# Head-0 numerators of the attention stage as three products of rounded halves, with a new order of work in the pairs

**Profiler page.** How to read it: one execution, slowest core, us unless ns; L and a number is a source line. 1 busy time by engine, 2 the same in 40 slices (tenths; PEclk the granted TensorE clock), 3 DMA queues, 4 the chain that set the end, 5 groups by cost and what they waited for, 6 DMA issues and landing times.

```text
span 958.1 us, 14653 instructions
## 1 busy us (share of the span) xinstructions
PE 953.4 (100%) x5796; PEld 892.4 (93%) x5796; DVE 561.3 (59%) x581; ACT 453.1 (47%) x618; POOL 91.9 (10%) x68
## 2 busy tenths in 40 slices
PE   9999999999999999999999999999999999999998
PEld 9999999998999999999999999999999999999997
DVE  5888889867787544355435486756644344433232
ACT  5666688765445433234423365453633234333332
POOL 2222287710000000000000000000000000000000
PEclk9999999999999999999999999999999999999999
DMA  5222233373676755363536137575777363555411
GB/s 176 82 82 79 73 81 82 123 316 115 263 259 254 292 222 223 141 240 132 233 139 246 67 153 276 223 271 218 287 286 290 139 238 133 234 201 227 165 45 66
DMA packets 46035, 176.57 MB, mean 184 GB/s; under 512 B 23456, under 2 KB 24096, under 8 KB 33696
## 3 DMA queue, kind: packets, MB, share of 16 engines
q1 hardware_dynamic: 45840, 175.65, 49.6%
q10 hardware_dynamic: 144, 0.20, 0.1%
HBM read 124.98 MB, written 50.86 MB: 184 GB/s over the span
## 4 chain that ended last, share of the span: by engine, by line
PE 99%; DVE 0%; ACT 0%; issue 0%; ACTq 0%; POOL 0%; POOLq 0%
PE out_ps L1220 42%; PE up_ps L1193 37%; PE qn_ps L1162 6%; PE kv_ps L1135 6%; PE proj_ps L1065 5%; PE qn_ps L1151 2%; PE kv_ps L1138 1%; PE qn_ps L1272 0%; PE kv_ps L1119 0%; DVE g_lo L931 0%; PE proj_ps L1101 0%; DVE row_max L793 0%; DVE u L796 0%; ACT k_phi L540 0%; DVE h_up L958 0%
## 5 line engine op out<-in xcount | busy, mean ns | idle before, releaser
L1220 PE MATMUL out_ps<-g_hi,d_ring 128*128 128x512 f32 (+1 forms) x1536 | 378.2, 336 | 0.1
L1193 PE MATMUL up_ps<-xo_hi,w_ring 128*128 128x384 f32 x1344 | 359.1, 336 | 0.0
L1220 PEld LDWEIGHTS out_ps<-g_hi,d_ring 128*128 128x128 f32 x1536 | 268.5, 189 | 30.3 <-DVE g_lo L931 0.4
L1220 PE MATMUL out_ps<-g_lo,d_ring 128*128 128x512 f32 (+1 forms) x768 | 257.9, 336 | 0.0
L1193 PEld LDWEIGHTS up_ps<-xo_hi,w_ring 128*128 128x128 f32 x1344 | 245.1, 188 | 1.7 <-issue 1.3
L1193 PE MATMUL up_ps<-xo_lo,w_ring 128*128 128x384 f32 x672 | 225.3, 335 | 0.0
L1220 PEld LDWEIGHTS out_ps<-g_lo,d_ring 128*128 128x128 f32 x768 | 145.4, 189 | 15.2
L637 ACT ACTIVATE taps<-up_ps 128x384 f32<-128x384 f32 x144 | 69.7, 484 | 120.0 <-PE up_ps L1193 119.8
L1193 PEld LDWEIGHTS up_ps<-xo_lo,w_ring 128*128 128x128 f32 x672 | 126.1, 188 | 0.1
L958 DVE TENSOR_TENSOR h_up<-taps,up_ps 128x384 f32<-128x384 f32 x48 | 26.6, 554 | 163.8 <-PE up_ps L1193 163.8
L931 DVE TENSOR_TENSOR g_lo<-t_up,g_hi 128x1536 fp32r<-128x1536 f32 x48 | 84.4, 1759 | 50.9 <-ACT g_hi L630 50.9
(11 more groups left out here) (100 smaller groups left out, 943.5 us busy)
## 6 DMA issues: line engine op xcount, KB each, us to landing
w_ring<-up_split SPq DMA_DIRECT2D x32, 1792.0 KB, 7.6
d_ring<-down_split SPq DMA_DIRECT2D x32, 1024.0 KB, 9.4
up_split<-w_ring SPq DMA_DIRECT2D x16, 1792.0 KB, 6.7
down_split<-d_ring SPq DMA_DIRECT2D x16, 1024.0 KB, 8.8
qk_raw<-qk SPq DMA_DIRECT2D x31, 320.0 KB, 3.0
w_raw<-w_up SPq DMA_DIRECT2D x16, 512.0 KB, 8.6
d_raw<-w_down SPq DMA_DIRECT2D x16, 512.0 KB, 6.8
v_ones<-v SPq DMA_DIRECT2D x16, 320.0 KB, 3.6
```

What stands on the lines that cost most here:

```text
L1193: last = nc.tensor.matmul(up_ps[:, bank, 0:HALF], w_ring[:, q % RING, s, cols], o[:, b, k, :], start=(first and m == 0), stop=(m == 5), sk ...
L1220: last = nc.tensor.matmul(out_ps[:, at:at + piece.stop - piece.start], d_ring[:, q % RING, s, r, cols], g[:, q % 2, r, piece], start=(i == ...
```

**Starting point.**

| | us |
|---|---|
| median of 3 runs | 959.55 (959.49 to 959.75) |
| the profiled execution | 959.9 |
| its span in the profile | 958.1 |
| PE / PE weight load busy | 953.4 / 892.4 |
| DVE busy | 561.3 |
| ACT busy | 453.1 |
| POOL busy | 91.9 |

**Task.**

```python
def phi(x):
    proj = np.einsum('bhsd,df->bhsf', x, w_phi)              # 64 -> 128 features
    proj = proj - np.max(np.abs(proj), axis=-1, keepdims=True)
    return np.concatenate([np.exp(proj), np.exp(-proj)], axis=-1)
q_p, k_p = phi(q), phi(k)
kv = np.einsum('bhsf,bhsd->bhfd', k_p, v)
z = np.sum(k_p, axis=2)
num = np.einsum('bhsf,bhfd->bhsd', q_p, kv)
den = np.einsum('bhsf,bhf->bhs', q_p, z)[..., None] + 1e-06
attn = num / den
# then h = x @ w_in, an activation, g @ w_out, twice
```

**Modification.** In pairs 1 to 14 the numerators of head 0 are no longer two float32 products for each of two column halves. `q_high` (ScalarE) and `q_low` (GpSimd) split the query features, `keep_kv` (VectorE) and `kv_low` (GpSimd) split the key-value sums, and TensorE does three products in place of each float32 one. The second half of the key-value sums, `key_values(p - 1, 1)`, runs one pair later, between the transpose of head 1 and the projection of the queries; head 1's numerators now come before head 0's. The keys' maximum is taken in two steps.

```diff
+            def kv_low(p):
+                pool.wait_ge(kv_hi_ok, p)
+                nc.gpsimd.tensor_tensor(kv_lo[:, :, :, :], kv[:, :, 0:2, :], kv_hi[:, :, :, :].bitcast(F32), ALU.subtract
+                                        ).then_inc(kv_lo_ok, 1)
+            def q_low(p):
+                for sign in range(2):
+                    pool.wait_ge(qT_hi_ok, 2 * p + sign - 1)
+                    nc.gpsimd.tensor_tensor(qT_lo[:, sign, :], qT_phi[:, sign, 0:seq],
+                                            qT_hi[:, sign, :].bitcast(F32), ALU.subtract).then_inc(qT_lo_ok, 1)
...
+            with pool.Fori(2, X_PREP) as p:
+                q_low(p - 1)
                 split_lo(p + 1, 0)
+                kv_low(p - 1)
                 split_lo(p + 1, 1)
             for p in range(X_PREP, last_pair):
+                q_low(p - 1)
                 split_lo(p + 1, 0)
+                kv_low(p - 1)
                 at = p - X_PREP
                 if at == 0:
                     first_x_sums()
...
                 split_lo(p + 1, 1)
+            q_low(last_pair - 1)
+            kv_low(last_pair - 1)
...
+            def q_high(p):
+                act.wait_ge(qT_phi_ok, 2 * p + 1)
+                for sign in range(2):
+                    nc.scalar.activation(qT_hi[:, sign, :], qT_phi[:, sign, 0:seq], ACT.Copy).then_inc(qT_hi_ok, 1)
...
-            def pair(p, prepare=0):
+            def pair(p, prepare=0, rounded=False):
+                if rounded:
+                    q_high(p - 1)
+                split_hi(p + 1, 0)
                 q_features(p - 1, 1)
-                split_hi(p + 1, 0)
...
                 k_features(p)
-                keep_num(p - 1, 0)
-                keep_num(p - 1, 1)
                 split_hi(p + 1, 1)
+                if used(p - 1):
+                    keep_num(p - 1, 1)
+                    keep_num(p - 1, 0)
+                else:
+                    keep_num(0, 0)
+                    keep_num(0, 1)
                 q_features(p, 0)
...
+            def subtract_key_max(p):
+                proj = groups_of(proj_ps)
+                for some, ready, n, done in ((slice(0, tiles), half_proj_ok, p, half_max_ok),
+                                             (slice(tiles, groups), proj_ok, 2 * p + 1, max_ok)):
+                    dve.wait_ge(ready, n)
+                    nc.vector.tensor_reduce(row_max[:, 0, some], proj[:, some, :], AX_X, ALU.max, apply_absolute_value=True
+                                            ).then_inc(done, 1)
...
+                if rounded:
+                    dve.wait_ge(kv_sb_ok, 2 * (p + 1))
+                    nc.vector.tensor_copy(kv_hi[:, :, :, :], kv[:, :, 0:2, :]).then_inc(kv_hi_ok, 1)
...
-            def pair(p, final=False):
-                subtract_max(p, 0)
+            def pair(p, final=False, rounded=False):
+                subtract_key_max(p)
                 if used(p - 1):
+                    keep_kv(p - 1, rounded)
+                    invert(p - 2, 1)
                     normalise(p - 2)
                 subtract_max(p, 1)
                 invert(p - 1, 0)
-                keep_kv(p)
-                if not final:
-                    invert(p - 1, 1)
+                if final:
+                    keep_kv(p)
...
+            def rounded_numerators(p):
+                pe.wait_ge(kv_lo_ok, p)
+                pe.wait_ge(qT_lo_ok, 2 * p)
+                for half in range(2):
+                    cols = slice(half * n_half, (half + 1) * n_half)
+                    last = product(nums(0)[:, half, :],
+                                   [(kv_hi[:, sign, :, :].rearrange("p a c -> p (a c)"),
+                                     kv_lo[:, sign, :, :].rearrange("p a c -> p (a c)"),
+                                     qT_hi[:, sign, cols], qT_lo[:, sign, cols]) for sign in range(2)])
+                last.then_inc(num_ok, 1)
...
-            def pair(p, final=False):
+            def pair(p, final=False, rounded=False):
                 project(p, 0)
                 transpose_q(p - 1, 1)
-                numerators(p - 1, 0)
+                key_values(p - 1, 1)
+                project(p, 1)
                 numerators(p - 1, 1)
-                project(p, 1)
+                if rounded:
+                    rounded_numerators(p - 1)
+                else:
+                    numerators(p - 1, 0)
                 key_values(p, 0)
-                key_values(p, 1)
-                if not final:
+                if final:
+                    key_values(p, 1)
+                else:
                     transpose_q(p, 0)
```

More of the change, by code:

```diff
@@ L151, in build @@
             qT_phi = sb("qT_phi", [P, 2, groups * P])
+            qT_hi = sb("qT_hi", [P, 2, seq], F32R)
+            qT_lo = sb("qT_lo", [P, 2, seq], F32R)
+            kv_hi = sb("kv_hi", [P, 2, 2, head_dim], F32R)
+            kv_lo = sb("kv_lo", [P, 2, 2, head_dim], F32R)
             words = 6 * seq_cols + (2 * tiles + 2) * kv_cols + 6 * feat + groups * (2 + 5 * feat)
+            words += 4 * seq + 8 * head_dim
             sb("to_last_slot", [P, 2 * d_model + 3 * HALF + 14 * block_cols + 8 * d_model - words])
@@ L203, in build @@
         proj_ok = sem("proj_ok")
+        half_proj_ok = sem("half_proj_ok")
+        half_max_ok = sem("half_max_ok")
         max_ok = sem("max_ok")
@@ L209, in build @@
         qT_phi_ok = sem("qT_phi_ok")
+        qT_hi_ok = sem("qT_hi_ok")
+        qT_lo_ok = sem("qT_lo_ok")
+        kv_hi_ok = sem("kv_hi_ok")
+        kv_lo_ok = sem("kv_lo_ok")
         num_ok = sem("num_ok")
@@ L340, in load_raw_down @@
                     sp.wait_ge(qk_lo_ok, 2 * n_pairs - 1)
+                    sp.wait_ge(num_ok, 2 * last_pair)
                 else:
@@ L387, in _ @@
                 load_qk(p, 0)
+                load_qk(p, 1)
                 load_v(p - 1)
-                load_qk(p, 1)
             load_raw_up(2)
@@ L483, in _ @@
             split_lo(1, 1)
-            with pool.Fori(1, X_PREP) as p:
+            split_lo(2, 0)
+            split_lo(2, 1)
+            with pool.Fori(2, X_PREP) as p:
+                q_low(p - 1)
                 split_lo(p + 1, 0)
+                kv_low(p - 1)
                 split_lo(p + 1, 1)
             for p in range(X_PREP, last_pair):
+                q_low(p - 1)
                 split_lo(p + 1, 0)
+                kv_low(p - 1)
                 at = p - X_PREP
@@ L555, in keep_num @@
                     act.wait_ge(xT_ok, p)
-                act.wait_ge(num_ok, 2 * p + h + 1)
+                act.wait_ge(num_ok, 2 * p + 2 - h if used(p) else h + 1)
                 rows = rows_of(h)
@@ L690, in _ @@
             with act.Fori(2, X_PREP + 1) as p:
-                pair(p)
+                pair(p, rounded=True)
             for p in range(X_PREP + 1, last_pair):
-                pair(p, p - X_PREP)
+                pair(p, p - X_PREP, rounded=True)
+            q_high(last_pair - 1)
             q_features(last_pair - 1, 1)
             k_features(last_pair)
+            keep_num(last_pair - 1, 1)
             keep_num(last_pair - 1, 0)
-            keep_num(last_pair - 1, 1)
             w_split(2, 0)
@@ L817, in subtract_max @@
                                         ALU.subtract).then_inc(u_ok, 1)
+            def subtract_key_max(p):
[5 more added lines that the diff above has]
+                                            ).then_inc(done, 1)
+                dve.wait_ge(half_max_ok, p)
+                dve.wait_ge(max_ok, 2 * p + 1)
+                dve.wait_ge(qT_ok, 2 * p)
+                nc.vector.tensor_tensor(u[:, :, :], proj, row_max[:, 0, :].unsqueeze(2).to_broadcast([P, groups, feat]),
+                                        ALU.subtract).then_inc(u_ok, 1)
             def invert(p, half):
@@ L840, in normalise_last, with keep_kv @@
                 nc.vector.tensor_tensor(rows, rows, last_den, ALU.mult).then_inc(xT_ok, 1)
-            def keep_kv(p):
+            def keep_kv(p, rounded=False):
                 dve.wait_ge(kv_ok, 2 * (p + 1))
@@ L979, in _ @@
             pair(1)
-            with dve.Fori(2, n_pairs - 1) as p:
-                pair(p)
-            pair(last_pair, final=True)
+            with dve.Fori(2, X_PREP + 1) as p:
+                pair(p, rounded=True)
+            with dve.Fori(X_PREP + 1, last_pair) as p:
+                pair(p, rounded=True)
+            pair(last_pair, final=True, rounded=True)
             keep_c11(0)
@@ L1075, in project @@
                     cols = slice(t * P, (t + 1) * P)
-                    product(of[:, t * 2 * feat:(t + 1) * 2 * feat],
-                            [(qk_hi[:, w, cols], qk_lo[:, w, cols], w_bd_hi[:, 0:2 * feat], w_bd_lo[:, 0:2 * feat])])
+                    last = product(of[:, t * 2 * feat:(t + 1) * 2 * feat],
+                                   [(qk_hi[:, w, cols], qk_lo[:, w, cols], w_bd_hi[:, 0:2 * feat], w_bd_lo[:, 0:2 * feat])])
+                    if w == 0 and t == tiles // 2 - 1:
```

(38 more changed lines are left out.)

**Effect.** Change in run time: +2.4%.

The changed kernel takes 982.65 us (981.59 to 983.22), the kernel before 959.52 us beside it: 1.0239 times as long (95% interval 1.0222 to 1.0257), 23.1 us more. The forecast was 961.5 us. The profiled execution has a span of 980.6 us.

What follows compares the result with a forecast made beforehand. TensorE was taken to bound the attention stage, with GpSimd short of time in pairs 9 to 12: 959.55 us less 4.2 saved by rounded products plus 6.1 of waits gave 961.5 us, between 957.0 and 964.5.

Steps and rivals of the forecast that it cites:

- 4.2 us of gain on TensorE: Attention stage: rounded products in place of head 0's float32 numerators save 0.30 us a pair, 4.2 us over 14 pairs.
- 6.1 us of waiting for GpSimd: Pairs 9 to 12 need some 53 us on GpSimd against 48.2 on TensorE; TensorE waits 6.1 us from pair 10 on.
- it just fits: Outside pairs 9 to 12, VectorE (10.6 us busy a pair, about 11 after) and ScalarE just fit.
- The saving of the rounded products: Head 0's numerators: twelve rounded products at 1.64 us replace float32 ones at 1.94, saving 0.30 us a pair.
- the new order changes no work on TensorE: Attention pairs: the moved key products and the new order were said to change no work on TensorE.
- The other side: GpSimd's backlog absorbed by work already ahead, waits about 1 us, time 956.4 us; faster by over 0.2% had chance 0.25.

Runs made afterwards that it cites:

- the kernel without holds in its steady pairs: Full change with the rounded key-value sums cast from PSUM and GpSimd waiting for VectorE's normalisation: 965.14 us, 1.0051 times the kernel before.

**Why the prediction was wrong.**

The forecast was 961.5 us with 957.0 to 964.5, and 982.65 was measured. It named 4.2 us of gain on TensorE and 6.1 us of waiting for GpSimd. The waiting is there in about that size, and less than half of the gain. What was missing is larger than both: VectorE standing still. With most of that taken away the kernel is 5.0 us slower than before, and not 23.1.

**The main cause, which the prediction did not have: VectorE stands still while GpSimd runs, on a chain where the new order left it no room.** The prediction took VectorE's busy time, 10.6 us a pair and about 11 after, against 12.05 us of TensorE, and said that it just fits. The step failed twice. First, a cast of 256 columns that takes 0.29 us alone took 1.43 us in the median, because it was issued during a GpSimd subtraction of 1.58 us and ended with it; the normalisation, 0.76 us alone, took 3.24 us behind one weight remainder of 2.90 us.

Second, the share of busy time was the wrong measure: with the key-value sums moved in front of the queries' projection, the copies of the sums, a reciprocal, the normalisation, a maximum and a subtraction stand in one row between two points of TensorE. That row was 8.3 us of a pair of 13.30 us, and TensorE's work beside it is 7.5 us, as the kernel without holds in its steady pairs has it (from 78.39 to 85.91 in its chain). Without the 1.15 us of standing still the row is 7.1 us and just fits; with it TensorE waits for 0.8 us, and the transposes and the projection behind the wait take 0.27 us more (0.76 and 1.76 us instead of 0.55 and 1.70). Together that is the 1.07 us between 13.30 and 12.23.

What shows it: with the cast read from PSUM instead of SBUF, two casts that run during GpSimd's instruction at 0.28 us each, the kernel took 970.31 us, 12.3 less. Of this only 0.2 us a pair lie in the steady pairs, where the normalisation was then held (1.65 us); the rest lies in pairs 9 to 15, where the normalisation now came at another time and took 1.17 and 1.26 us in place of its 3.24. With a wait added besides, so that GpSimd starts its late work only after the normalisation, it took 965.14 us against 960.12 of the kernel before; the steady pair fell from 13.30 to 12.23 us. So the two changes together give back 1.9 of the 2.4 per cent (ratios 1.0239 and 1.0051): 5.0 us more than the kernel before instead of 23.1.

That GpSimd's load is not the point in the steady pairs is shown by a changed order of its instructions, with the same work: 976.17 us. The hold moved from the cast (0.29 us) to the normalisation, which then took 2.16 us. And it needs no rounding: the new order with plain float32 numerators took 967.49 us with the normalisation at 2.02 us, and 964.36 us when a wait kept GpSimd out of its way.

The Trainium skill has a rule for this. Its page "SBUF — State Buffer", section "SBUF: two separate sides", has an exclusive lock between VectorE and GpSimd: a VectorE instruction in a two-port mode, or one with two SBUF inputs where GpSimd's reads SBUF, and a GpSimd instruction exclude each other for the whole instruction. The traces agree as far as they go: the cast from SBUF and the product of two SBUF tensors were held, while the casts from PSUM (0.28 us) and the reciprocal, with one input (1.94 us), ran on beside GpSimd. That the cast runs in a two-port mode, no trace shows. That it is a lock and not another kind of sharing is told by two things. The held instruction ends at one distance behind GpSimd's, whatever the overlap was: 0.14 to 0.16 us (cast), and 0.61 or 0.62 us (normalisation) behind remainders of 1.54 to 2.90 us in four kernels. And GpSimd is held in turn: a remainder that began before the held normalisation had ended took 2.05 us instead of 1.56.

The kernel before carried the sign already: its normalisation took 1.02 to 1.04 us in most pairs, 2.40 in one, and 0.75 where GpSimd was idle. A row read for the prediction had it too: GpSimd's first sum of 256 weight columns took 1.25 us, and the next one of the same size, without a normalisation beside it, 0.74:

```profile
130.24 1.04 DVE L828 TENSOR_TENSOR xT<-num,den 128x576 f32 x1
...
131.83 0.74 POOL L464 TENSOR_TENSOR w_raw<-w_raw 128x256 f32<-128x256 f32 x1
```

It was off the chain, so it cost nothing there.

**The waiting for GpSimd in the pairs that prepare was right in total.** The forecast was 2.5, 1.6, 0.5 and 1.5 us for pairs 10 to 13, 6.1 in all. In the kernel with the cast from PSUM and the wait on GpSimd, the distance from pair 9 to pair 14 is 67.10 us where five pairs of 12.23 are 61.15: 5.95 us, by pair about 3.0, 0.7, 0.3 and 1.9, and the chain runs through GpSimd's work there. How much of it the added wait and the short holds that are left cause is not separated; without that wait the distance is 66.66 us, 5.5 more than 61.15, with a stretch at a clock of 0.55 in it. In the changed kernel this waiting is mixed with the holds: pairs 9 to 15 cost 15.9 us more than before, 5.0 with the cast from PSUM, 2.0 with nothing rounded.

**The saving of the rounded products was right, the gain of a pair was not.** Twelve products were put at 1.64 us and took 1.58 on a stretch without waits, against 1.94 forecast for the float32 ones that they replace. Between the two kernels in the new order whose steady pairs have no waits, with and without rounding, the pair differs by the 0.30 us of the forecast (12.23 and 12.53). But the prediction said that the new order changes no work on TensorE. That step failed: without any rounding and without holds a steady pair took 12.53 us instead of 12.35, since the queries' projection behind the key-value sums takes 1.87 us instead of 1.69 (1.93 with rounding). So a pair that runs without waits gains 0.12 us (12.35 less 12.23), 1.7 us over 14 pairs, and not 4.2. Why the projection is slower in that place is not settled: the first weights behind the key-value sums are loaded 0.15 us late in both kernels, with no releaser shown in the one with rounding, and behind a remainder of GpSimd's that ended 0.04 us earlier in the one without.

**Two smaller terms were not seen.** The pairs before the first rounded one lose 0.95 us to the new order. And where the holds left TensorE 0.92 us of work in 4 us, its granted clock fell to 0.53 in the following 3.1 us, about the lower of its two levels; the keys' projection took 3.04 us instead of 1.76 in pair 14 and 2.63 in pair 15 (at 0.59, behind 4.09 us with 1.84 us of work), some 2.1 us on top of the waits themselves.

**The other side.** The way to a faster kernel was named as a GpSimd backlog absorbed by work ahead. It was not absorbed, and even with the steady pairs free of holds the kernel is 0.5% slower than before.

**What to carry to other kernels.**

Before giving GpSimd more work, look at which VectorE instructions read and write SBUF alone and lie on or near the chain: here the cast and the product of two tensors were exposed, the reciprocal was not. Such an instruction can cost what is left of GpSimd's on top of its own time, here 1.1 to 2.5 us more for instructions of 0.3 and 0.8 us, and reading from PSUM or making GpSimd wait took that away. Where an instruction of one shape has very different least and median durations (294 and 1434 ns), look for what ran beside it; "issue" time that grows behind its start in the chain (1.88 us behind the held normalisation, 0.60 behind the free one) is another sign. When an order is changed, add up the row of one engine's instructions between two points of the bounding engine, since its busy share over the pair does not show that.

**What the runs showed that was not expected.**

- The hold moves. Taking the cast away, or letting it run first, only let the next exposed instruction meet GpSimd: the steady pair was 13.30 us as changed, 13.09 without rounding, 13.10 with the cast from PSUM and 13.5 with GpSimd's order changed, and fell only when both were kept clear (12.23, and 12.53 without rounding).
- One wait more on an engine made the kernel faster: 967.49 to 964.36 us by a wait on GpSimd alone, with the kernel before at 959.57 and 960.12 us beside them.
- A normalisation of 0.76 us took 3.24 us, more than four times as long, behind one long GpSimd instruction of 2.90 us in pairs 13 and 14. It does get in between two GpSimd instructions in a row: in the kernel before it ended 0.63 us behind the one that it had met (130.65 and 131.28 us), and the next one was the one that took longer (1.25 us instead of 0.74).
